# Attention behind two gated layers: probabilities scaled from PSUM before the turn, value products that give columns of x

### What does this kernel compute?

```python
def _attn_ref(q, k, v, n_global, n_local):
    scores = scale * np.matmul(q, k.transpose(0, 1, 3, 2)) + bias   # bias = -slope[h] * dist
    scores = np.where(keep, scores, -1000000000.0)                  # 8 global keys, 96 local ones
    scores = scores - np.max(scores, axis=-1, keepdims=True)
    a = np.exp(scores)
    a = a / (np.sum(a, axis=-1, keepdims=True) + 1e-09)
    return np.matmul(a, v)
# x = attention output, heads side by side: (1536, 512)
r = np.maximum(x @ w_in, 0.0);  g = s * (r * r) + b;  x = g @ w_out      # layer 1
r = np.maximum(x @ w_in2, 0.0); g = r * r;            out = g @ w_out2   # layer 2
```

### What does the change do?

Behind the lead (pairs 16 to 47), the exponentials are written over the pair's scores in the PSUM bank `ps_s`, with their sums by the activation's accumulator; both heads' scores have been read by then. ScalarE adds 1e-9 to the sums, VectorE takes the reciprocals and scales the exponentials from PSUM into `probs` in SBUF; the transposes wait for that. Transposes are ordered by key segment, so that both heads stand side by side, and a pair's value products become two products (one for each key segment) with the 128 columns of V of both heads as weights and the 256 columns of both heads' turned probabilities as moving data. They give columns of x, of which the two diagonal blocks of 64 by 128 are used. ScalarE and VectorE split these into `x_hi` and `x_lo`, pair by pair. The division of the rows, the transposes of the rows and the splits of a whole tile go away behind the lead; in the lead they stay. The layout of V puts the two heads side by side, with the ones around them. The score products of the next pair wait for the scaling instead of the reading of the scores.

```diff
 score_products (TensorE)
-                pe.wait_ge(scores_read, 2 * n)
+                pe.wait_ge(probs_scaled, 2 * scaled(n))
+            def transpose_scaled(n, j, bank):
+                pe.wait_ge(probs_scaled, 2 * scaled(n) + 2)
+                for seg in range(2):
+                    for h in range(2):
+                        c = 2 * seg + h
+                        last = nc.tensor.transpose(bank[:, c * P:(c + 1) * P],
+                                                   probs[:, j % 2, h * WIN + seg * P:h * WIN + (seg + 1) * P], ident[:])
+                last.then_inc(pt_ready, 1)
+            def weigh_scaled(n, j, bank, v):
+                pe.wait_ge(pt_copied, n + 1)
+                for seg in range(2):
+                    first = 2 * seg * VB + VB - D
+                    last = nc.tensor.matmul(bank[:, 0:2 * P], v[:, first:first + 2 * D],
+                                            probs_t[:, j % 2, 2 * seg * P:(2 * seg + 2) * P],
+                                            start=(seg == 0), stop=(seg == 1))
+                last.then_inc(pv_ready, 1)
 step (TensorE)
-                        value_products(n - 1, before_j, ps_b, values[:, before_j])
+                        weigh_scaled(n - 1, before_j, ps_b, values[:, before_j])
                 def turn():
                     if new:
-                        pe.wait_ge(rows_ready, n)
-                        transpose_probs(n, j, ps_b)
+                        pe.wait_ge(xp_lo_done, 2 * scaled(n))
+                        transpose_scaled(n, j, ps_b)
                 if boundary:
                     down_hi(s - 1, before_j, CT)
-                    transpose_rows(tile - 1, ps_h[:, 1], s)
                     down_lo(s - 1, before_j, CT, True)
-                    up(u, s, g, j, turn)
+                    up(u, s, g, j, attention, turn)
                 else:
-                    if pending and j == 1:
-                        pe.wait_ge(xt_lo_done, tile)
                     if begun or not attention:
                         up(u, s, g, j)
-                    if pending and j == 0:
-                        transpose_rows(tile - 1, ps_h[:, 1], s)
 ScalarE
+            def exponentials_to_scale(n, j, bank):
+                for h in range(2):
+                    act.wait_ge(scores_read, 2 * n + 2)
+                    nc.scalar.activation(bank[:, h * WIN:(h + 1) * WIN], scores[:, j % 2, h * WIN:(h + 1) * WIN],
+                                         ACT.Exp, bias=nmax[:, j % 2, h:h + 1], scale=-1.0,
+                                         accum_out=sums[:, j % 2, h:h + 1]).then_inc(probs_ready, 1)
+                act.wait_ge(probs_ready, 2 * n + 2)
+                nc.scalar.activation(sums[:, j % 2], sums[:, j % 2], ACT.Copy, bias=1.0e-9).then_inc(sums_ready, 1)
+            def split_pair_hi(n, tile, j, bank):
+                act.wait_ge(pv_ready, n + 1)
+                for h in range(2):
+                    nc.scalar.copy(x_of_head(x_hi, tile, j, h), out_of_head(bank, h)).then_inc(xp_hi_done, 1)
 step (ScalarE)
-                if boundary:
-                    split_xt_hi(tile - 1, ps_h[:, 1])
+                if pending:
+                    split_pair_hi(n - 1, tile - 1 if j == 0 else tile, (j - 1) % HP, ps_b)
                 if new:
-                    exponentials(n, j)
+                    exponentials_to_scale(n, j, ps_s)
 VectorE
+            def scale_probs(n, j, bank):
+                dve.wait_ge(sums_ready, scaled(n) + 1)
+                nc.vector.reciprocal(inverse[:], sums[:, j % 2]).then_inc(scale_link, 1)
+                dve.wait_ge(scale_link, scaled(n) + 1)
+                wait(dve, pt_ready, n - 1)
+                for h in range(2):
+                    nc.vector.tensor_scalar(probs[:, j % 2, h * WIN:(h + 1) * WIN], bank[:, h * WIN:(h + 1) * WIN],
+                                            inverse[:, h:h + 1], None, ALU.mult).then_inc(probs_scaled, 1)
+            def split_pair_lo(n, tile, j, bank):
+                for h in range(2):
+                    dve.wait_ge(xp_hi_done, 2 * scaled(n) + h + 1)
+                    nc.vector.tensor_tensor(x_of_head(x_lo, tile, j, h), out_of_head(bank, h),
+                                            x_of_head(x_hi, tile, j, h), ALU.subtract).then_inc(xp_lo_done, 1)
 lead (VectorE)
                 normalise_led(LED - 3)
+                scale_probs(LED, LED, s_bank[LED % 2])
                 normalise_led(LED - 2)
 step (VectorE)
                 if new:
                     negated_scores(n, j, ps_s)
-                if pending and not boundary:
-                    normalise(n - 1, (j - 1) % HP, tile - 1 if j == 0 else tile, ps_b)
-                if boundary:
-                    split_xt_lo(tile - 1, ps_h[:, 1])
+                if pending:
+                    split_pair_lo(n - 1, tile - 1 if j == 0 else tile, (j - 1) % HP, ps_b)
                 if new and not is_last_pair(u, g, j):
                     split_next(tile, j)
+                if new:
+                    scale_probs(n, j, ps_s)
...
```

More of the change, by code:

```diff
@@ L93, in block_mixed_stack @@
         nmax = sb("nmax", [P, 2, 2])
+        sums = sb("sums", [P, 2, 2])
+        inverse = sb("inverse", [P, 2])
         rowsum = sb("rowsum", [P, 1])
@@ L188, in block_mixed_stack @@
         rows_ready = sem("rows_ready")
+        sums_ready = sem("sums_ready")
+        scale_link = sem("scale_link")
+        probs_scaled = sem("probs_scaled")
+        xp_hi_done = sem("xp_hi_done")
+        xp_lo_done = sem("xp_lo_done")
         xt_ready = sem("xt_ready")
@@ L275, in split, with scaled, x_of_head, out_of_head @@
             return n - LED
+        def scaled(n):
+            return n - LED
+        def x_of_head(x, tile, j, h):
+            return xt_part(x, tile)[h * D:(h + 1) * D, j]
+        def out_of_head(bank, h):
+            return bank[h * D:(h + 1) * D, h * P:(h + 1) * P]
         PLACES = 2 * HP
@@ L405, in head @@
                                  ).then_inc(all_loaded, 16)
-                    v_own = v_in[:, :, h * VB:h * VB + D].rearrange(
+                    v_own = v_in[:, :, VB - D + h * D:VB + h * D].rearrange(
                         "(i b p) r d -> b p r i d", b=B, p=HP)
@@ L493, in value_products, with transpose_rows @@
                 last.then_inc(pv_ready, 1)
-            def transpose_rows(tile, bank, relus=0):
-                wait(pe, relu_done, relus)
+            def transpose_rows(tile, bank):
                 pe.wait_ge(rows_ready, HP * tile + HP)
@@ L502, in transpose_rows, with up @@
                 last.then_inc(xt_ready, 1)
-            def up(u, s, g, j, between=lambda: None):
+            def up(u, s, g, j, attention=0, between=lambda: None):
                 tokens = tokens_of(u)
                 wait(pe, relu_done, s - 1)
-                if is_first(g) and j == 0 and layer_of(u) == 0:
-                    pe.wait_ge(xt_hi_done, (tokens[0] + tokens[1]) // P)
+                opens = is_first(g) and j == 0 and layer_of(u) == 0
+                if opens:
+                    if attention:
+                        pe.wait_ge(xp_hi_done, 2 * HP * NG * u)
+                    else:
+                        pe.wait_ge(xt_hi_done, (tokens[0] + tokens[1]) // P)
                 pe.wait_ge(win_hi_done, s + 1)
@@ L517, in up @@
                                      start=(k == 0), stop=False)
-                if is_first(g) and j == 0 and layer_of(u) == 0:
-                    pe.wait_ge(xt_lo_done, (tokens[0] + tokens[1]) // P)
+                if opens:
+                    if attention:
+                        pe.wait_ge(xp_lo_done, 2 * HP * NG * u)
+                    else:
+                        pe.wait_ge(xt_lo_done, (tokens[0] + tokens[1]) // P)
                 for k in range(KC):
@@ L576, in turn @@
                     wait(pe, pt_copied, n - 1)
+                    if n == LED:
+                        transpose_scaled(n, n % HP, t_bank[n % 2])
+                        return
                     transpose_probs(n, n % HP, t_bank[n % 2], n < SP_PAIRS)
@@ L679, in step @@
                     if isinstance(n, int) and n - 1 == LED:
-                        led_value_products(LED, ps_b)
+                        pe.wait_ge(led_v_loaded[place(LED)], 16 * (LED // PLACES + 1))
+                        weigh_scaled(LED, before_j, ps_b, led_values(LED))
                     else:
                         pe.wait_ge(v_loaded[before_j], 16 * (tile - LEAD + (1 if j > 1 else 0)))
-                        value_products(n - 1, before_j, ps_b, values[:, before_j])
+                        weigh_scaled(n - 1, before_j, ps_b, values[:, before_j])
                 def turn():
                     if new:
-                        pe.wait_ge(rows_ready, n)
-                        transpose_probs(n, j, ps_b)
+                        pe.wait_ge(xp_lo_done, 2 * scaled(n))
+                        transpose_scaled(n, j, ps_b)
                 if boundary:
                     down_hi(s - 1, before_j, CT)
```

(46 more changed lines are left out.)

### What did one profiled run look like?

One profiled execution on the slowest core, in us unless ns is written; L12 is line 12 of the kernel. 1 busy time (PEld: TensorE's weight loads), 2 busy tenths in 40 slices (PEclk: granted clock), 3 DMA queues, 4 the chain that ended last, 5 costly groups with the idle time before them and its releaser, 6 DMA issues.

```text
span 628.7 us, 10327 instructions
## 1 busy us (share of the span) xinstructions
PE 622.0 (99%) x3085; PEld 521.2 (83%) x3085; DVE 307.7 (49%) x747; ACT 311.1 (49%) x564; POOL 306.5 (49%) x251
## 2 busy tenths in 40 slices
PE   8999999999999999999999999999999999999997
PEld 6888888888888888877888888888888888888886
DVE  8768766655877666553333342233433322333333
ACT  5665555554655555553444454444544444544443
POOL 7236555554565555634444444444444444444442
PEclk9999999999999999999999999999999999999999
DMA  7878443222222221012332300000010000100001
GB/s 179 217 239 256 139 135 101 76 75 80 73 68 69 67 67 43 1 34 102 100 100 100 102 4 1 0 0 0 4 65 1 0 0 0 67 0 0 0 0 67
DMA packets 20035, 41.38 MB, mean 66 GB/s; under 512 B 3040, under 2 KB 9312, under 8 KB 20000
## 3 DMA queue, kind: packets, MB, share of 16 engines
q1 hardware_dynamic: 19424, 40.75, 21.9%
q10 hardware_dynamic: 576, 0.20, 0.2%
HBM read 37.80 MB, written 3.15 MB: 65 GB/s over the span
## 4 chain that ended last, share of the span: by engine, by line
PE 96%; DVE 2%; issue 1%; ACT 0%; POOL 0%; DVEq 0%; ACTq 0%; POOLq 0%
PE ps_y L549 14%; PE ps_h L516 14%; PE ps_y L541 14%; PE ps_y L543 14%; PE ps_h L521 14%; PE ps_h L526 14%; PE ps_b L490 4%; PE ps_b L474 2%; PE ps_y L490 1%; PE ps_s L465 1%; PE ps_s L463 1%; PE ps_h L501 1%; PE ps_s L449 1%; DVE work L910 1%; PE ps_y L556 1%
## 5 line engine op out<-in xcount | busy, mean ns | idle before, releaser
L1224 POOL TENSOR_TENSOR wout_lo<-w_raw,wout_hi 128x512 fp32r<-128x512 f32 x96 | 124.9, 1301 | 190.6 <-ACT wout_hi L827 190.6
L1129 DVE TENSOR_SCALAR g_hi<-square,gate 128x512 fp32r<-128x512 f32 x96 | 68.9, 718 | 281.1 <-ACT square L861 281.1
L541 PE MATMUL ps_y<-g_hi,wout_hi 128*128 128x512 f32 x384 | 150.2, 391 | 0.0
L543 PE MATMUL ps_y<-g_hi,wout_lo 128*128 128x512 f32 x384 | 149.6, 390 | 0.0
L1218 POOL TENSOR_TENSOR win_lo<-w_raw,win_hi 128x512 fp32r<-128x512 f32 x96 | 125.2, 1304 | 18.2 <-ACT win_hi L741 13.5
L855 ACT ACTIVATE relu<-ps_h 128x512 f32<-128x512 f32 x96 | 57.5, 599 | 117.7 <-PE ps_h L526 116.6
L827 ACT CAST wout_hi<-w_raw 128x512 fp32r (+1 forms) x96 | 59.7, 621 | 109.4 <-PE ps_y L549 106.5
L549 PE MATMUL ps_y<-g_lo,wout_hi 128*128 128x512 f32 x384 | 106.4, 398 | 0.9 <-DVE g_lo L1136 0.9
L516 PE MATMUL ps_h<-x_hi,win_hi 128*128 128x512 f32 (+1 forms) x380 | 104.9, 398 | 0.0
L521 PE MATMUL ps_h<-x_lo,win_hi 128*128 128x512 f32 (+1 forms) x380 | 102.0, 390 | 0.0
L526 PE MATMUL ps_h<-x_hi,win_lo 128*128 128x512 f32 (+1 forms) x380 | 101.9, 390 | 0.0
(11 more groups left out here) (107 smaller groups left out, 483.3 us busy)
## 6 DMA issues: line engine op xcount, KB each, us to landing
w_raw<-w_in SPq DMA_DIRECT2D x32, 512.0 KB, 3.6
qk_raw<-qk_in SPq DMA_DIRECT2D x67, 192.0 KB, 3.3
values<-v_in SPq DMA_DIRECT2D x40, 132.0 KB, 2.1
out<-tables SPq DMA_DIRECT2D x8, 256.0 KB, 2.6
out<-work SPq DMA_DIRECT2D x4, 256.0 KB, 2.1
w_raw<-qk_in SPq DMA_DIRECT2D x4, 192.0 KB, 4.6
qk_raw<-qk_in SPq DMA_DIRECT2D x4, 128.0 KB, 3.6
w_raw<-qk_in SPq DMA_DIRECT2D x4, 128.0 KB, 3.1
```

The costliest lines, as they stand in the source:

```text
L541: nc.tensor.matmul(ps_y[:, k, 0:n], wout_hi[:, j % 2, k * P:(k + 1) * P], g, start=bank_read is not None, stop=False)
L543: nc.tensor.matmul(ps_y[:, k, 0:n], wout_lo[:, j % 2, k * P:(k + 1) * P], g, start=False, stop=False)
L1129: nc.vector.tensor_scalar(g_hi[:, j % 2, 0:size], squares, s_gate, b_gate, ALU.mult, ALU.add).then_inc(g_hi_done, 1)
L1224: nc.gpsimd.tensor_tensor(wout_lo[:, j % 2], raw[:, CT:], wout_hi[:, j % 2], ALU.subtract).then_inc(wout_lo_done, 1)
```

### What were the times without the change?

| what | value |
| --- | --- |
| median of 3 runs | 630.7 us (630.55 to 630.87) |
| the profiled execution's own time | 630.53 us |
| its span in the trace | 628.7 us |
| TensorE (PE) busy | 622.0 us, 99% of the span |
| VectorE (DVE) busy | 307.7 us, 49% |
| ScalarE (ACT) busy | 311.1 us, 49% |
| GpSimd (POOL) busy | 306.5 us, 49% |
| chain that ended last | PE 96%, DVE 2%, issue 1% |
| granted TensorE clock | 0.999 |
| TensorE's waits on other engines | 1.3, 0.9 and 0.6 us, once each |

### What was predicted before the run?

TensorE, with no visible gap in attention steps, was taken as the bound. Dropped row transposes and the value-product swap together gave about -3 us, against 0.7 us charged for the longer chain: 628.4 us, range 625.0 to 632.0 us.

### What happened to the run time?

Run time stayed within half a per cent, down by 0.46%.

The kernel after took 627.74 us (median of 5, 627.70 to 627.96) against 630.70 us before: 2.96 us less, ratio 0.9954 with a 95% interval of 0.9940 to 0.9969. The profiled execution took 627.96 us, its span is 626.2 us.

What follows compares the result with a forecast made beforehand.

Steps and rivals of the forecast that it cites:

- Eight tiles give back 2.8 to 3.5 us: TensorE, tiles behind the lead: dropping four row transposes per tile, 0.35 us a group plus up to 0.08 us, saves this.
- The forecast allowed 0.08 us: TensorE, around each group of row transposes: up to 0.08 us estimated for the change of operand shapes.
- The two wide value products for four small ones: TensorE, 32 pairs: two f32 products of 256 columns replace a pair's value products; between -1.6 and +2.9 us in all.
- the 0.90 us for four wide instructions: TensorE, a pair's new value products: four recorded instructions at 225 ns spacing, from recorded groups of four, make 0.90 us.
- the old cost, 0.81 us from start to start: TensorE, a pair's old value products: 0.81 us, perhaps 0.95 us with the slow start of the products behind them.
- I charge 0.7 us, and nothing in later rounds: Scores to transposes, first round: lagging VectorE holds some turns by tenths, 0.7 us in all; later rounds cost nothing.
- The chain was forecast at 2.4 us: Scores to transposes, with sums, reciprocal and two scalings added: 2.4 us estimated, of which the exponentials alone are 0.91 us.
- The strongest way to the other side: First 16 steps: VectorE sets the pace, each turn waits 0.35 us, 5.6 us in all, giving 633 us; slower overall 0.19.

### Why was the prediction right, and where its terms were off?

The forecast was 628.4 us, 2.3 us less than before; 627.74 us was measured, 2.96 us less. The direction and the main cause were right. Three terms were mis-sized, two one way and one the other, and that the total came so close is partly luck: the gains were larger than forecast by about 2.5 us, the costs by about 1.7 us.

The main cause of the gain is the work that TensorE no longer does for finished rows: four transposes for each of eight tiles. In the steps with attention (a step makes one slice of the inner size for 512 tokens) TensorE has hardly a gap, so what it drops there comes off the end. With the eight groups of four row transposes put back in the changed kernel, and nothing else, it took 631.44 us, 3.9 us more.

- "Eight tiles give back 2.8 to 3.5 us": right in kind, too small. A group took 0.35 us to the next group's start, but a step with one was 0.48 us longer than a step without. The first products behind a group start more slowly as well: 0.31 us from the first to the second, and 0.23 us in the same step of the kernel after. The forecast allowed 0.08 us for that and still stopped short; it should have taken the difference of two whole steps, 7.80 against 7.31 us, which the trace of the kernel before had ready. Timelines of this place, first before, then after:

```profile
215.77 0.60 PE L501 MATMUL ps_h<-ident,x_rows 128*128 128x128 f32 x4
216.13 0.48 PE L541 MATMUL ps_y<-g_hi,wout_hi 128*128 128x512 f32 x1
216.44 0.40 PE L543 MATMUL ps_y<-g_hi,wout_lo 128*128 128x512 f32 x1
```

```profile
214.99 0.39 PE L584 MATMUL ps_y<-g_hi,wout_hi 128*128 128x512 f32 x1
215.22 0.39 PE L586 MATMUL ps_y<-g_hi,wout_lo 128*128 128x512 f32 x1
```

- The two wide value products for four small ones, "between -1.6 and +2.9 us", taken as nearly even in the total of about -3 us: the gain was at the very edge. Made alone in the kernel before, the swap took 1.57 us off, about 0.05 us for each of 32 pairs. With the slow start of the twelve products behind them counted in (four of them take 0.91 us where nothing slows them), the wide products cost 0.89 us and the small ones 0.94 us. So the 0.90 us for four wide instructions was about right, and what failed was the low end of the old cost, 0.81 us from start to start.
- "I charge 0.7 us, and nothing in later rounds", for the longer way from the scores to the transposes of the probabilities: this step failed. It cost 2.1 us, 0.9 us in the second step of round 0 and 1.2 us in the second step of round 1. The chain was forecast at 2.4 us from the last row maximum to the scaled probabilities and measured 2.67 us, so the chain itself was 0.27 us too short. What was missed is that the rounds with attention open late on VectorE: the first step's gates come one chain behind the first products up, and the next pair's row maxima stand behind them (44.71 us, where the scores were there at 42.14 us). The forecast looked at one early step and let the next round pass.
- The lead, the part ahead of the steps, grew by about 0.3 us, for which no term stood (0.5 us in the trace of the kernel after, of which 0.2 us were there before any changed work). The growth falls where VectorE's first scaling was put among the divisions of the lead; this was not tried apart.

The traces say how much lateness was free. In steps 1 and 17, which waited, it is 3.6 us from the first row maxima to the transposes (44.71 to 48.31 us in step 1). In the other steps the transposes come about 4.75 us behind the first products up. So row maxima that begin up to 1.15 us behind the first products up, an estimate from these two numbers, cost nothing. They began 2.07 and 2.45 us behind in steps 1 and 17, 0.93 and 0.94 us one step later, and 0.10 us in step 9: the backlog wears off within a round and comes back with the next. In the kernel before they were late as well, 1.93 and 2.31 us, but its shorter chain hid that.

The strongest way to the other side, VectorE as the pace of the first 16 steps with 0.35 us of waiting in each, 633 us in all, was half true. VectorE does hold TensorE up, but in one step of each of two rounds. Two runs show it. With the row maxima of the late pair moved ahead of the gates, the first wait went (the step took 7.34 us where it had taken 8.20) and came back a step later (7.98 us where it had been 7.25), with no gain in time: 628.01 us. With two of VectorE's passes cut to 8 of 512 columns in the first three steps of these rounds, the time fell by 1.3 us to 626.30 us and no wait followed. So most of the give-back is VectorE's load there, not the order of one pair. VectorE's busy share doesn't show this: it was 85% in step 1 (6.97 of 8.20 us), and 84% in later steps (23.63 of 28.00 us) in which TensorE never waits for it.

The sum in short, by the runs: -3.9 us for the row transposes, -1.6 us for the products, +2.1 us of waits and +0.3 us in the lead make -3.1 us; 2.96 us less was measured.

### What carries over to other kernels?

Where one engine has no gaps, price a group of its instructions by the difference between two whole steps, one with and one without the group, not by its busy time: the change of operand shapes is paid by the neighbours. When work moves from the full engine to one that looks half idle, look at that engine at the start of every round, where its backlog is largest, and not at its mean. A wait that vanishes by a new order and returns one step later is a sign of load: here less work for that engine took most of it off, and the new order took nothing off.

### What did the runs show of the hardware?

A VectorE pass can take as long as a GpSimd instruction that it meets, nearly whatever its own size; this was seen at two sizes. The f32 gate pass of 512 columns took 0.54 us in the median and about 1.5 us where GpSimd's split of a weight ran. Timeline of VectorE and GpSimd in the kernel after:

```profile
99.42 1.48 POOL L1288 TENSOR_TENSOR win_lo<-w_raw,win_hi 128x512 fp32r<-128x512 f32 x1
99.67 1.51 DVE L1203 TENSOR_SCALAR g_f<-square,gate 128x512 f32<-128x512 f32 x1
```

Cut to 8 columns the pass took 0.28 us alone and 1.24 us behind GpSimd's split, and ended 0.03 us behind it; with 512 columns it ended 0.28 us behind it. So where the two meet, about 1 us of VectorE's pass is not its own work, and cutting columns saves only the last 0.25 us or so. No run moved GpSimd's split out of the way. The Trainium skill, "SBUF — State Buffer", section "SBUF: two separate sides", says that GpSimd and a VectorE instruction in a two-port mode, or with two inputs in SBUF beside a GpSimd instruction that reads SBUF, share one pair of ports by an exclusive lock, held for a whole instruction, and that the other "fully blocks". The ends of the two passes agree with that; no run shows in which mode the gate pass ran.

Scaling 256 columns of f32 from PSUM took 0.48 us, and an exponential with a sum by the accumulator needs a second, recorded instruction of 0.2 us: 0.4 us for the pair of heads, and 0.2 us more for adding 1e-9 to the two sums on ScalarE. These 0.6 us are part of the 2.67 us from the last row maximum to the scaled probabilities.
